# Order of the last gate and output products in a float32 attention and feed-forward kernel

**Profile.** The page is one execution under the profiler, slowest core; times in us unless marked ns, Lnnn a source line. Parts: engine busy times, 40 slices in busy tenths (PEclk is TensorE's granted clock), DMA queues, the critical chain, the costliest instruction groups (busy, mean ns, idle before and its releaser), DMA issues.

```text
span 735.8 us, 12356 instructions
## 1 busy us (share of the span) xinstructions
PE 709.6 (96%) x3924; PEld 608.1 (83%) x3924; DVE 427.1 (58%) x663; ACT 328.1 (45%) x634; POOL 399.7 (54%) x471
## 2 busy tenths in 40 slices
PE   7799999999999999999999999989999999999997
PEld 4566666666666599999999999969999999999996
DVE  5787888888887344522355556563452235555554
ACT  4677778787877411111334343421111123333433
POOL 4767878878777723424645445372251464454531
PEclk9899999999999999999999999999999999999999
DMA  7325334433422211102211221231201222111202
GB/s 227 92 81 144 106 88 111 148 91 88 122 75 99 71 59 53 35 29 79 70 60 57 60 83 57 100 113 63 81 21 43 67 62 77 57 57 64 79 14 86
DMA packets 25114, 58.31 MB, mean 79 GB/s; under 512 B 3476, under 2 KB 5524, under 8 KB 25096
## 3 DMA queue, kind: packets, MB, share of 16 engines
q1 hardware_dynamic: 23368, 54.94, 24.6%
q10 hardware_dynamic: 1728, 3.15, 1.1%
HBM read 51.43 MB, written 3.15 MB: 74 GB/s over the span
## 4 chain that ended last, share of the span: by engine, by line
PE 61%; DVE 22%; issue 8%; ACT 7%; POOL 1%; DVEq 0%; ACTq 0%; POOLq 0%
PE bank L864 15%; PE bank L866 15%; PE bank L865 15%; DVE work_c L750 6%; PE bank L803 6%; PE bank L789 4%; DVE minus_max L671 4%; DVE pt L648 3%; DVE row_alone L657 3%; PE bank L820 3%; DVE work_a L747 3%; ACT work_a L588 3%; ACT g_high L473 2%; PE bank L823 2%; DVE k_mask L638 2%
## 5 line engine op out<-in xcount | busy, mean ns | idle before, releaser
L343 POOL TENSOR_TENSOR gate_cell<-identity 1x1 f32<-1x1 f32 x151 | 28.9, 192 | 272.7 <-PE bank L866 251.2
L750 DVE TENSOR_TENSOR work_c<-work_a,work_b 128x384 f32<-128x384 f32 x64 | 83.8, 1309 | 73.8 <-ACT work_a L588 73.8
L671 DVE TENSOR_REDUCE minus_max<-bank 128x1 f32<-128x768 f32 x96 | 91.3, 953 | 37.1 <-PE bank L823 36.6
L504 ACT ACTIVATE weights<-bank,minus_max 128x768 f32<-128x768 f32 x96 | 86.6, 902 | 37.1 <-DVE minus_max L671 34.2
L436 POOL TENSOR_TENSOR ring_low<-ring_raw,ring_high 128x512 fp32r<-128x512 f32 (+2 forms) x52 | 99.3, 1909 | 4.3
L864 PE MATMUL bank<-x_high,ring_high 128*128 x288 | 96.3, 334 | 0.0
L865 PE MATMUL bank<-x_low,ring_high 128*128 x288 | 96.2, 334 | 0.0
L866 PE MATMUL bank<-x_high,ring_low 128*128 x288 | 96.2, 334 | 0.0
L386 POOL TENSOR_SCALAR weights<-weights,row_inv,row_uniform 128x768 f32<-128x768 f32 x96 | 93.3, 978 | 0.0
L789 PE MATMUL bank<-identity,weights 128*128 128x128 f32 x576 | 85.2, 280 | 7.7 <-DVE pt L648 5.5
L864 PE MATMUL bank<-y_high,ring_high 128*128 128x384 f32 x256 | 86.9, 339 | 1.6 <-ACT work_b L586 1.6
(11 more groups left out here) (91 smaller groups left out, 1352.7 us busy)
## 6 DMA issues: line engine op xcount, KB each, us to landing
ring_raw<-w_up SPq DMA_DIRECT2D x12, 768.0 KB, 4.3
ring_raw<-w_in SPq DMA_DIRECT2D x32, 256.0 KB, 2.7
out_raw<-w_out SPq DMA_DIRECT2D x32, 256.0 KB, 2.6
q_raw<-q_t SPq DMA_DIRECT2D x16, 384.0 KB, 4.8
k_raw<-k_t SPq DMA_DIRECT2D x16, 384.0 KB, 5.6
both_raw<-q_t SPq DMA_DIRECT2D x16, 192.0 KB, 3.3
both_raw<-k_t SPq DMA_DIRECT2D x16, 192.0 KB, 3.4
v_raw<-v_r SPq DMA_DIRECT2D x16, 192.0 KB, 2.4
```

Of the source, the lines that this page charges most:

```text
L504: nc.scalar.activation(weights[:, i, :].rearrange("p (j k) -> p j k", j=2), bank[:, 2 * (i % 2):2 * (i % 2) + 2, 0:HALF], ACT.Exp, bias=mi ...
L671: nc.vector.tensor_reduce(minus_max[:, s:s + 1], bank[:, 2 * (i % 2):2 * (i % 2) + 2, 0:HALF], AX.XY, ALU.max, negate=True).then_inc(max_r ...
L750: nc.vector.tensor_tensor(work_c[:, j, :], work_a[:, j, :], work_b[:, j, :], ALU.add).then_inc(g_ready, 1)
```

**Starting point.**

- time, median of 3: 738.65 us
- profiled execution: its own time, its span: 737.58 us, 735.8 us
- TensorE matmul busy: 709.6 us, 96%
- VectorE busy: 427.1 us, 58%
- ScalarE busy: 328.1 us, 45%
- GpSimd busy: 399.7 us, 54%
- mean granted TensorE clock: 0.992
- `g_low` of the last half written (start + length), batch 0: 492.60 + 0.56 us
- the same, batch 1: 727.52 + 0.56 us
- GpSimd cuts the last output weight, batch 0: 478.18 to 480.50 us
- GpSimd cuts the next batch's two first weights: 480.46 to 485.97, 486.05 to 491.60 us
- addition `work_c` of the first half of chunk 15, batch 0 and batch 1: 3.85 us, 0.56 us

**Reference program.**

```python
# x: (1536, 512), the output of an attention over 2 x 8 heads, 768 positions
h = np.maximum(np.maximum(x @ w1, x @ w2), x @ w3)   # 512 -> 768
y = h @ w_out                                         # 768 -> 512
# second feed-forward part
u = y @ w_in                                          # 512 -> 2048
g = np.where(u >= 1, u, np.where(u <= -1, 0.0, (u + 1) ** 2 / 4.0))
out = g @ w_out2                                      # 2048 -> 512
```

**Modification.** The last two chunks are taken out of the loops. TensorE now runs hidden(14), hidden(15), mix(13), mix(14), mix(15), where it ran hidden(14), mix(13), hidden(15), mix(14), mix(15). Chunk 15's gate gets a third pair of buffers, since the pair of chunk 13 has not been read when it is written, and ScalarE's wait for the buffer is left out for it. VectorE and ScalarE do the same work in the same order.

```diff
-        *[(f"g_high{i}", [P, S], F32R) for i in range(2)],
-        *[(f"g_low{i}", [P, S], F32R) for i in range(2)],
+        *[(f"g_high{i}", [P, S], F32R) for i in range(3)],
+        *[(f"g_low{i}", [P, S], F32R) for i in range(3)],
...
+            def gate_hidden(c, n, own):
+
+                unit = 2 * FF_CHUNKS * b + 2 * c + 2 * n
+                for j in two:
+
+                    act.wait_ge(clamped, unit + (j + 1))
+                    nc.scalar.activation(work_b[:, j, :], side_bank(j), ACT.Relu,
+                                         bias=minus_one[:, :]).then_inc(side_free[j], 1)
+                    nc.scalar.activation(work_a[:, j, :], work_a[:, j, :], ACT.Square, bias=one_half[:, :],
+                                         scale=0.5).then_inc(squared, 1)
+                    if j == 0 and own < 2:
+                        act.wait_ge(mixed, FF_CHUNKS * b + c + (n + 1))
+                    act.wait_ge(g_ready, unit + (j + 1))
+                    high_of(g_high[own][:, j * HALF:(j + 1) * HALF], work_c[:, j, :]).then_inc(g_high_ready, 1)
+
+            with act.Fori(0, FF_CHUNKS - 3, 2) as c:
+                for n in two:
+                    gate_hidden(c, n, n)
+            gate_hidden(FF_CHUNKS - 2, 0, 0)
+            gate_hidden(FF_CHUNKS - 2, 1, 2)
...
-            def mix(f, n, start=False, stop=False):
+            def mix(f, n, own, start=False, stop=False):
...
-                    done = three(bank[:, t, 0:D_OUT], (g_high[n][:, at], g_low[n][:, at]),
+                    done = three(bank[:, t, 0:D_OUT], (g_high[own][:, at], g_low[own][:, at]),
...
-            mix(0, 0, start=True)
-            with pe.Fori(2, FF_CHUNKS - 1, 2) as f:
+            mix(0, 0, 0, start=True)
+            with pe.Fori(2, FF_CHUNKS - 3, 2) as f:
                 hidden(f, 0)
-                mix(f - 1, 1)
+                mix(f - 1, 1, 1)
                 hidden(f + 1, 1)
-                mix(f, 0)
-            mix(FF_CHUNKS - 1, 1, stop=True)
+                mix(f, 0, 0)
+            hidden(FF_CHUNKS - 2, 0)
+            hidden(FF_CHUNKS - 1, 1)
+            mix(FF_CHUNKS - 3, 1, 1)
+            mix(FF_CHUNKS - 2, 0, 0)
+            mix(FF_CHUNKS - 1, 1, 2, stop=True)
```

More of the change, by code:

```diff
@@ L157, in program @@
     out_raw, out_high, out_low = ([f[f"{n}{i}"] for i in two] for n in ("out_raw", "out_high", "out_low"))
-    g_high, g_low = ([f[f"{n}{i}"] for i in two] for n in ("g_high", "g_low"))
+    g_high, g_low = ([f[f"{n}{i}"] for i in range(3)] for n in ("g_high", "g_low"))
     h_high, h_low, y_high, y_low = (f[n] for n in ("h_high", "h_low", "y_high", "y_low"))
@@ L579, in _ @@
                                 bank[:, 3 * j + n, 0:HALF]).then_inc(y_high_ready, 1)
-            with act.Fori(0, FF_CHUNKS - 1, 2) as c:
-                for n in two:
[L582 to L593, removed]
+            def gate_hidden(c, n, own):
[11 more added lines that the diff above has]
+            with act.Fori(0, FF_CHUNKS - 3, 2) as c:
+                for n in two:
+                    gate_hidden(c, n, n)
+            gate_hidden(FF_CHUNKS - 2, 0, 0)
+            gate_hidden(FF_CHUNKS - 2, 1, 2)
             act.wait_ge(out_stored, 16 * TILES * b + 16 * TILES)
@@ L741, in _, with gate_hidden @@
                                                 ALU.subtract).then_inc(y_low_ready, 1)
-            with dve.Fori(0, FF_CHUNKS - 1, 2) as c:
-                for n in two:
[L744 to L756, removed]
+            def gate_hidden(c, n, own):
+                unit = 2 * FF_CHUNKS * b + 2 * c + 2 * n
+                for j in two:
+                    dve.wait_ge(chunk_summed[j], STREAMED * b + c + (UP_CHUNKS + MID_CHUNKS + n + 3))
+                    nc.vector.tensor_scalar(work_a[:, j, :], side_bank(j), -1.0, 1.0,
+                                            ALU.max, ALU.min).then_inc(clamped, 1)
+                    dve.wait_ge(squared, unit + (j + 1))
+                    nc.vector.tensor_tensor(work_c[:, j, :], work_a[:, j, :], work_b[:, j, :],
+                                            ALU.add).then_inc(g_ready, 1)
+                    dve.wait_ge(g_high_ready, unit + (j + 1))
+                    at_g = slice(j * HALF, (j + 1) * HALF)
+                    nc.vector.tensor_tensor(g_low[own][:, at_g], work_c[:, j, :],
+                                            g_high[own][:, at_g].bitcast(F32),
+                                            ALU.subtract).then_inc(g_low_ready, 1)
@@ L757, in _ @@
+            with dve.Fori(0, FF_CHUNKS - 3, 2) as c:
+                for n in two:
+                    gate_hidden(c, n, n)
+            gate_hidden(FF_CHUNKS - 2, 0, 0)
+            gate_hidden(FF_CHUNKS - 2, 1, 2)
             dve.wait_ge(out_stored, 16 * TILES * b + 16 * TILES)
```

**Predicted.** TensorE was taken to bound both feed-forward parts, with the gate chain about one half-chunk behind. Batch 0's -2.8 us and batch 1's +2.4 us summed to -0.4 us, giving 738.3 us, range 737.2 to 740.6 us.

**Effect.** Run time stayed within half a per cent, down by 0.24%.

The changed kernel took 736.1 us (median of 20 runs, 735.16 to 740.06), the kernel before 738.38 us (median of 20, 737.22 to 741.18). The ratio estimated from all runs is 0.9976 with a 95% interval of 0.9967 to 0.9985: 1.8 us less, between 1.1 and 2.4 us. The forecast was 738.3 us with a range of 737.2 to 740.6 us.

What follows compares the result with a forecast made beforehand.

Steps and rivals of the forecast that it cites:

- the gain in batch 0: End of batch 0: the wait for the split gate goes, 5.2 us saved less 2.4 us of new waits, 2.8 us.
- just when TensorE is ready: End of batch 0: GpSimd's first cut of the next weights, 7.8 us long from about 484.7 us, ends near 492.5 us.
- the loss in both batches: Chunk 15's gate product waits for ScalarE's reads of chunk 14: 0.9 and 1.3 us, 2.4 us with restarts, in each batch.
- these two terms: The two batch ends: -2.8 us in batch 0 and +2.4 us in batch 1, sum -0.4 us.
- an earlier chain of chunk 14: Way to a faster kernel: chunk 14's chain runs earlier than now, at most 1 us a batch; faster given 0.15.
- the nine matmuls at half clock: End of batch 0, old order: nine matmuls at about 0.43 us instead of 0.23 us, another 1.7 us.
- the two old waits: End of batch 0, old order: TensorE waits 2.01 us and then 1.02 us for the split gate.
- The three terms named: Old order's cost at the end of batch 0: waits of 2.01 and 1.02 us, and 1.7 us at half clock.
- The total of 5.2 us: End of batch 0: the time saved by the new order before taking off 2.4 us of new waits.
- The risk that didn't come: Both batches: new waits, 2.2 us within 3.4 us, drop the clock, costing 1.7 us each, 741.6 us; slower given 0.23.

**Why the prediction was wrong.**

**The main cause of the outcome.** The changed kernel took 736.1 us beside 738.38 us, by the ratio 1.1 to 2.4 us less. Three changes of stretches make the steady part of this. The end of batch 0 became 2.55 us shorter in the profiles (25.97 to 23.42 us), since TensorE no longer waits for a gate chain that GpSimd's cuts slow. The end of batch 1 became 2.22 us longer (20.59 to 22.81 us), through waits for ScalarE. The tail behind the last matmul became 0.84 us shorter (5.31 to 4.47 us), through the form of the loops and not through the order. With +0.11 us in between, they make -1.1 us. The rest does not repeat from run to run and, as far as the profiles tell, goes with the granted clock of single executions. The new order in batch 0 alone, with the tail of the new form, took 733.5 us, ratio 0.9946; in batch 1 alone 739.38 us, ratio 1.0022. With the old order put back in the new form, the kernel took 737.59 us, ratio 0.9991.

**What held: the gain in batch 0.** The prediction said that GpSimd's cuts of the next batch's weights slow VectorE's gate chain, so that TensorE waits for the last split gate, and that the new order hides this; it put 2.8 us on it. Measured 2.55 us. One addition took 3.85 us beside the cut and 0.56 us with the cut held back. Holding it back alone brought nothing, ratio 1.0014: TensorE then waited 3.61 us for the cut. In the new order GpSimd begins this cut only when the last split gate is written, and TensorE still has the rest of product 14 and all of product 15 to run. The forecast had the cut end "just when TensorE is ready"; it ended at 491.83 us, 0.05 us after TensorE was, and batch 1's first matmul started 0.59 us behind the one before it instead of 0.24 us, which is about what the gain fell short by.

**What held: the loss in both batches.** The prediction said that chunk 15's gate product would wait for ScalarE's reads of the side banks, 0.9 and 1.3 us and 2.4 us with restarts. Measured: waits of 0.77 and 1.01 us, and 2.22 us on the end of batch 1, alike in three executions (22.81, 22.80, 22.82 us). Together the two ends give -2.55 + 2.22 = -0.33 us, where the prediction had -0.4 us.

**What failed: the sum ended at these two terms.** It took all that lies outside the two batch ends as unchanged, without a reason. The tail was not unchanged. It was 5.31 to 5.32 us in the three profiles with the old loops and 4.46 to 4.47 us in the five with the last two chunks written out, whatever their order. With the old loops an 8 KB fetch of instructions lands among the last stores, and eight packets then trail alone, 80 ns each; with the new ones that queue carries nothing there. The third pair of buffers alone, in the old loops, kept 5.32 us and the fetch. So the -0.84 us belongs to the form of the loops, which changed on TensorE, VectorE and ScalarE together; which of them matters was not tried. That the fetch is what holds the stores up is inferred from the two coming and going together; no run moved the fetch by itself, and the fetch took 0.31 us in the trace, less than the tail lost. The Trainium skill, page "Runtime: NRT & Kernel Launch", section "Instruction fetch mechanics", says that an engine's sequencer fetches its next instructions over a DMA queue of its own while it executes. The trace agrees that such fetches go through the DMA engines. The prediction also saw only one way to a faster kernel, an earlier chain of chunk 14, and gave it 0.15; the gain came from elsewhere.

**What failed: one profile of the old order stood for all.** The steady terms, -2.55, +0.11, +2.22 and -0.84 us, make -1.1 us, the small end of the measured interval. Off the measured 738.38 us they give 737.3 us, still just inside the forecast's range; what took the kernel out of it, to 736.1 us, is, as far as the runs show, how often executions meet half clock, for which the sum had no term. The end of batch 0 in the old order was 25.97, 26.00 and 26.06 us in three profiles and 27.51 us in a fourth, where half clock lasted past the second wait; the changed kernel's was 23.42 us twice, at full clock. So some executions of the old order lose 1.5 us more. The front was 468.08 to 468.26 us at full clock and 468.71 to 470.26 us in the five profiles with half clock near its start, whatever the kernel; it was 0.71 us shorter in the changed kernel's first profile than before, and 0.36 us in its second. The clock of the executions that were only timed points the same way: of 29 of the kernel before none had a mean granted clock above 0.997 (median 0.993), of the changed kernel's 20 three had 1.000 (735.16 to 735.40 us) and most 0.994 to 0.998. How the rest, 0.7 us by the ratio and 1.2 us by the medians, divides between front and batch end stays open, since the mean clock does not say where it fell.

**What was wrongly explained, without harm to the sum.** The prediction counted 1.7 us for the nine matmuls at half clock between the two old waits. In a run whose clock stayed full there (waits of 2.15 and 2.49 us instead of 2.01 and 1.02 us) the batch end took 26.06 us all the same: the clock's loss was taken out of the second wait. The three terms named, 2.01, 1.02 and 1.7 us, make only 4.7 us, and not 5.2 us. The total of 5.2 us was right by another way, 25.97 us less 20.59 us and one matmul of 0.24 us; its split was not.

**The risk that didn't come.** The prediction feared that the new waits would drop the clock, for 741.6 us. Granted clock over both batch ends of the changed kernel is 1.00. The Trainium skill, page "TensorE: Matmul & The Clock Gate", section "Part 1: The HAM clock gate", says the array's clock is 1.2 or 2.4 GHz by how busy the engine has been. The rows show both levels, and a wait of 2.01 us went before half clock in one run and one of 2.15 us didn't in another.

**What is not certain.** The changed kernel measured once more had a ratio of 0.9989 (0.9976 to 1.0002) against 0.9976 (0.9967 to 0.9985) the first time, and the kernel before with nothing but unused buffers 0.9985 (0.9968 to 1.0003). Differences of a microsecond between whole times are at the limit of what so many runs tell. The stretches in the profiles, equal within 0.01 us in two profiles of the changed kernel at its batch ends and in the tail, carry the account of the -1.1 us.

**What to carry to other kernels.**

Work out a reordering stage by stage, and apply it only to the stage where it pays: here batch 0 gains 2.55 us from it and batch 1 loses 2.22 us, and the order in batch 0 alone took 733.5 us. When a change takes iterations out of loops, look at the profile's tail and its instruction queue too, since the stretches that nobody touched can move. And before an interfering piece of work is moved to a later place, ask what will be running there: held back by itself, the cut only turned a wait for the gate into a wait for the cut.

**What the runs showed of the hardware that was not expected.**

- A fetch of 8 KB of instructions among a kernel's last stores went with 0.85 us more behind the last matmul (5.31 to 5.32 us in three profiles against 4.46 to 4.47 us in five).
- TensorE dropped to half clock after a wait of 2.01 us and kept full clock after one of 2.15 us at the same point of the same order. Half clock that ended inside a later wait cost nothing (26.0 us in both cases); half clock that lasted past it cost 1.5 us (27.5 us).
- VectorE's addition of two operands was stretched to about the length of the GpSimd subtraction beside it: from 0.56 to 3.85 us beside one of 3.49 us, and to 1.3 or 1.5 us beside one of 1.29 us.
- The part ahead of the change, the same work in all eight profiles, took 468.1 to 468.3 us at full clock and up to 2.2 us more (470.26 us) where the granted clock fell between 10 and 30 us.
